# Attention in an LSH attention and MoE kernel: the transposes of the exponentials placed singly between score and value products

### What is the reference?

```python
q_bucket, k_bucket = ...            # 6 sign bits of q @ proj and of k @ proj
mask = q_bucket[:, :, :, None] == k_bucket[:, :, None, :]
scores = scale * np.matmul(q, k.transpose(0, 1, 3, 2))
scores = np.where(mask, scores, -1000000000.0)
attn = np.exp(scores - np.max(scores, axis=-1, keepdims=True))
attn = attn / (np.sum(attn, axis=-1, keepdims=True) + 1e-09)
x = np.matmul(attn, v)              # batch 2, heads 8, 768 positions, head size 64
...
x = (silu(xn @ w_gate) * (xn @ w_val)) @ w_out       # xn: x normalised; 1536 tokens of 512
...
out[do_compute] = xc + gate_w * (np.maximum(xc @ w1[e], 0.0) @ w2[e])    # 8 experts
```

### What does the change do?

The transposes of a unit's exponentials move from step u+1 to step u+2. There they no longer stand in two threes behind the second half of the scores, but singly: between the products of the first half of the scores and of the values, at the head of the step. The preparation step that stood between scores and values now comes behind them. The programs of the other engines are not changed. `prepare`, `BEFORE`, `AFTER` and the waits are as before.

```diff
--- before.py
+++ after.py
@@ -656,48 +656,60 @@
                                   ident_b[:, :], start=True, stop=True)
                 m.then_inc(s_prep)
 
-        def scores(u, step):
+
+        def score_product(u, step, n):
             h, j = divmod(u, NB)
             s = h % 2
             bank, half = (0, 0) if u % 2 == 0 else (1, 1)
             half = half if step == 0 else 1 - half
-            if j == 0 and step == 0:
-                pe.wait_ge(s_prep_act, n_copy(h, QT1))
-                if h == 0:
-                    pe.wait_ge(s_first_lh_out, 2)
-                else:
-                    pe.wait_ge(s_swap[s], n_swap(h))
-            if u >= 2 - step:
-                pe.wait_ge(s_masked, u - 1 + step)
-            o = score_ps[:, bank + half, 0:HALF]
-            keys = k_hl[:, s, half * HALF:(half + 1) * HALF]
-            pe.matmul(o, q_lh[:, s, j * P:(j + 1) * P], keys, start=True, stop=False)
-            pe.matmul(o, q_hl[:, s, j * P:(j + 1) * P], keys, start=False, stop=True).then_inc(s_score)
-
-        def transpose_exps(u, half):
-            if half == 0:
-                pe.wait_ge(s_exp, u + 1)
-            if u >= 1:
-                pe.wait_ge(s_et_lo, 2 * (u - 1) + half + 1)
-            for i in range(HB):
-                c = half * HALF + i * P
-                m = pe.transpose(et_ps[:, half, i * P:(i + 1) * P], exps[:, u % 3, c:c + P], ident[:, :])
-            m.then_inc(s_et)
-
-        def values(g, part):
+            if n == 0:
+                if j == 0 and step == 0:
+                    pe.wait_ge(s_prep_act, n_copy(h, QT1))
+                    if h == 0:
+                        pe.wait_ge(s_first_lh_out, 2)
+                    else:
+                        pe.wait_ge(s_swap[s], n_swap(h))
+                if u >= 2 - step:
+                    pe.wait_ge(s_masked, u - 1 + step)
+            m = pe.matmul(score_ps[:, bank + half, 0:HALF], (q_lh, q_hl)[n][:, s, j * P:(j + 1) * P],
+                          k_hl[:, s, half * HALF:(half + 1) * HALF], start=(n == 0), stop=(n == 1))
+            if n == 1:
+                m.then_inc(s_score)
+
+        def scores(u, step):
+            score_product(u, step, 0)
+            score_product(u, step, 1)
+
+
+        def transpose_block(u, half, i):
+            if not 0 <= u < UNITS:
+                return
+            if i == 0:
+                if half == 0:
+                    pe.wait_ge(s_exp, u + 1)
+                if u >= 1:
+                    pe.wait_ge(s_et_lo, 2 * (u - 1) + half + 1)
+            c = half * HALF + i * P
+            m = pe.transpose(et_ps[:, half, i * P:(i + 1) * P], exps[:, u % 3, c:c + P], ident[:, :])
+            if i == HB - 1:
+                m.then_inc(s_et)
+
+
+        def value_product(g, part, n):
+            if not 0 <= g < GROUPS:
+                return
             h = g // 2
-            if part == 0:
+            i, low = 2 * part + n // 2, n % 2
+            if part == 0 and n == 0:
                 pe.wait_ge(s_et_lo, 2 * (g * GROUP + GROUP))
                 pe.wait_ge(s_split, n_split(h, "v"))
                 if g >= 1:
                     pe.wait_ge(s_ov, g)
                 else:
                     pe.wait_ge(s_vec_out, 1)
-            for i in (2 * part, 2 * part + 1):
-                for n, et in enumerate((et_hi, et_lo)):
-                    m = pe.matmul(o_ps[:, 0:HALF], v_split[:, h % 3, i], et[:, g % 2, i],
-                                  start=(i == 0 and n == 0), stop=(i == NB - 1 and n == 1))
-            if part == 2:
+            m = pe.matmul(o_ps[:, 0:HALF], v_split[:, h % 3, i], (et_hi, et_lo)[low][:, g % 2, i],
+                          start=(i == 0 and low == 0), stop=(i == NB - 1 and low == 1))
+            if part == 2 and n == 3:
                 m.then_inc(s_pv)
 
         def turn_group(g):
@@ -741,26 +753,33 @@
         scores(0, 1)
         for u in range(LOOPS):
             h, j, g, part, prepare = loop_at(u)
+
             if u + 1 < UNITS:
-                scores(u + 1, 0)
+                score_product(u + 1, 0, 0)
+            transpose_block(u - 2, 0, 0)
+            if u + 1 < UNITS:
+                score_product(u + 1, 0, 1)
+            transpose_block(u - 2, 0, 1)
+            value_product(g, part, 0)
+            transpose_block(u - 2, 0, 2)
+            value_product(g, part, 1)
+            transpose_block(u - 2, 1, 0)
+            value_product(g, part, 2)
+            transpose_block(u - 2, 1, 1)
+            value_product(g, part, 3)
+            transpose_block(u - 2, 1, 2)
             if prepare and BEFORE[j] is not None:
                 prep_head(h + 1, BEFORE[j])
-            if 0 <= g < GROUPS:
-                values(g, part)
             if j == 5 and token_step(h, j) is not None:
                 transpose_tokens(0, token_step(h, j), prep_space(("tokens", token_step(h, j))))
             if u + 1 < UNITS:
                 scores(u + 1, 1)
-            if 0 <= u - 1 < UNITS:
-                transpose_exps(u - 1, 0)
             if prepare and AFTER[j] is not None:
                 prep_head(h + 1, AFTER[j])
             if j == 3 and token_step(h, j) is not None:
                 transpose_tokens(0, token_step(h, j), prep_space(("tokens", token_step(h, j))))
             if part == 0 and 0 <= g - 1 < GROUPS - 1:
                 turn_group(g - 1)
-            if 0 <= u - 1 < UNITS:
-                transpose_exps(u - 1, 1)
             if u == 1:
                 pe.wait_ge(s_vload, 2 * DMA)
                 pe.transpose(o_ps[:, 0:2 * KD], vectors_raw[:, :], ident[0:2 * KD, 0:2 * KD]).then_inc(s_vec)
```

### What does the profiler show before the change?

The page is one execution under the profiler, slowest core; times in us unless marked ns, Lnnn a source line. Parts: engine busy times, 40 slices in busy tenths (PEclk is TensorE's granted clock), DMA queues, the critical chain, the costliest instruction groups (busy, mean ns, idle before and its releaser), DMA issues.

```text
span 701.8 us, 12587 instructions
## 1 busy us (share of the span) xinstructions
PE 681.6 (97%) x4127; PEld 622.4 (89%) x4127; DVE 574.2 (82%) x1079; ACT 458.7 (65%) x935; POOL 273.2 (39%) x475
## 2 busy tenths in 40 slices
PE   7999999999999998799999999999999999999997
PEld 6899999999999987799999988989999988788886
DVE  5999999999899998997667799666667766699994
ACT  4888888889888879845454446434343445477881
POOL 6455555545755586683232232132222002013211
PEclk9999999999999999999999999999999998999999
DMA  4031231314031000312221221611033437789991
GB/s 137 25 101 38 89 89 26 91 53 151 24 91 25 23 24 1 121 54 67 91 61 61 61 90 61 238 63 61 31 91 103 141 128 250 294 298 377 380 335 36
DMA packets 43716, 78.60 MB, mean 112 GB/s; under 512 B 3961, under 2 KB 22401, under 8 KB 43648
## 3 DMA queue, kind: packets, MB, share of 16 engines
q1 hardware_dynamic: 42064, 73.89, 32.1%
q0 software_dynamic: 1280, 3.65, 1.5%
q10 hardware_dynamic: 304, 0.20, 0.1%
HBM read 63.99 MB, written 8.39 MB: 103 GB/s over the span
## 4 chain that ended last, share of the span: by engine, by line
PE 57%; DVE 4%; ACT 2%; issue 2%; POOL 0%; POOLq 0%; ACTq 0%; DVEq 0%
PE psum L793 23%; PE psum L814 14%; PE psum L941 6%; PE psum L981 6%; PE psum L834 1%; PE psum L879 1%; PE psum L958 1%; DVE w_split L1357 1%; PE psum L698 1%; PE psum L825 1%; ACT x_ops L1053 1%; DVE x_ops L1333 1%; ACT exps L1032 1%; PE psum L684 1%; DVE tokens L1450 0%
## 5 line engine op out<-in xcount | busy, mean ns | idle before, releaser
L793 PE MATMUL psum<-x_ops,w_split 128*128 128x384 f32 x1008 | 187.5, 338 | 5.6 <-DVE u L1450 1.6
L793 PEld LDWEIGHTS psum<-x_ops,w_split 128*128 128x128 f32 x1008 | 176.2, 188 | 12.9 <-DVE tokens L1450 2.2
L1357 DVE TENSOR_TENSOR w_split<-weight_raw,w_split 128x512 fp32r<-128x512 f32 (+1 forms) x158 | 138.8, 915 | 0.9 <-ACT w_split L1066 0.9
L1066 ACT CAST w_split<-weight_raw 128x512 fp32r<-128x512 f32 (+1 forms) x158 | 107.5, 726 | 17.2 <-PE psum L814 17.2
L1025 ACT CAST et_hi<-psum 128x384 fp32r<-128x384 f32 x192 | 87.8, 493 | 31.1 <-PE psum L684 30.8
L1307 DVE CUSTOM_DVE_ANT_0 masked<-psum,penalty 128x768 f32<-128x768 f32 x96 | 91.4, 952 | 15.9 <-DVE penalty L1298 7.6
L1316 DVE TENSOR_TENSOR et_lo<-psum,et_hi 128x384 fp32r<-128x384 f32 x192 | 97.3, 547 | 5.3 <-ACT et_hi L1025 4.6
L1032 ACT ACTIVATE exps<-masked,row_bias 128x768 f32<-128x768 f32 x96 | 91.7, 956 | 5.9 <-DVE row_bias L1307 5.9
L684 PE MATMUL psum<-ident,exps 128*128 128x128 f32 x576 | 92.2, 274 | 2.5 <-DVE et_lo L1316 2.0
L814 PE MATMUL psum<-w_split,act_hi 128*128 128x512 f32 x288 | 90.8, 396 | 0.0
L1700 POOL TENSOR_TENSOR weight_raw<-weight_raw 128x256 f32<-128x256 f32 x24 | 19.4, 807 | 156.2 <-DVE w_split L1357 87.4
(11 more groups left out here) (196 smaller groups left out, 1272.8 us busy)
## 6 DMA issues: line engine op xcount, KB each, us to landing
weight_raw<-in_moe_w_dram SPq DMA_DIRECT2D x46, 512.0 KB, 5.4
weight_raw<-in_moe_w_gate_dram SPq DMA_DIRECT2D x12, 512.0 KB, 3.5
weight_raw<-in_moe_w_val_dram SPq DMA_DIRECT2D x12, 512.0 KB, 3.6
weight_raw<-in_moe_w_out_dram SPq DMA_DIRECT2D x12, 512.0 KB, 3.6
q_lh<-q_hl SPq DMA_DIRECT2D x30, 192.0 KB, 2.9
xs<-in_moe_w_dram SPq DMA_DIRECT2D x9, 512.0 KB, 5.6
raw_more<-in_moe_w_dram SPq DMA_DIRECT2D x9, 512.0 KB, 5.5
v_raw<-in_v_dram SPq DMA_DIRECT2D x8, 384.0 KB, 4.6
```

What stands on the lines that cost most here:

```text
L793: m = pe.matmul(psum[:, bank_of(at), 0:HALF], weight(i + of_sums, part)[:, w], x_ops[:, n, x_part, kk], start=(n in (0, 1, 4) and kk == 0 ...
L1066: act.copy(weight(i, 0)[:, cols], raw_of(i)[:, cols]).then_inc(s_hi)
L1357: dve.tensor_tensor(weight(i, 1)[:, cols], raw_of(i)[:, cols], weight(i, 0)[:, cols].bitcast(f32), ALU.subtract).then_inc(s_lo)
```

### How fast was the old version?

| | |
|---|---|
| time, median of 3 runs | 702.82 us (701.71 to 706.12) |
| profiled execution | 703.59 us, span 701.8 us |
| TensorE (PE) busy | 681.6 us, 97% |
| VectorE (DVE) busy | 574.2 us, 82% |
| ScalarE (ACT) busy | 458.7 us, 65% |
| GpSimd (POOL) busy | 273.2 us, 39% |
| granted TensorE clock | 0.992 of full speed |

### Did it help?

Slower: a run takes 7.3% more time than it did.

| | before | after |
|---|---|---|
| time, median | 702.27 us (701.55 to 706.12) | 753.58 us (751.69 to 759.59) |
| ratio | | 1.0726 (95%: 1.069 to 1.0763) |
| span of the profiled execution | 701.8 us | 750.0 us |
| TensorE busy | 681.6 us, 97% | 697.3 us, 93% |
| first product of the expert layers starts | 281.0 us | 331.2 us |

Both kernels execute 12587 instructions. All of the loss lies ahead of the expert layers: they begin 50.2 us later, and from there to the end the kernel after takes 418.8 us against 420.8 us.

A forecast was written before the change was run, and what follows sets the result against it. TensorE was taken to set the pace in attention, busy all of the time from 60 to 100 us. A direct gain of about 0 and +37 us of waits, on 702.27 us before, gave 740 us, range 722 to 755.

The forecast's parts named there:

- the main mechanism: In attention, each value group's first product waits for ScalarE's late copy of the group before; TensorE stalls 1.15 to 1.2 us.
- The size of that wait: In attention, thirty of the 31 groups' waits for the group's copy, at 1.23 us, give +37 us.
- the other group's end of a head: Preparation on TensorE is longer, about 1.7 us, but ScalarE has one more copy, about 0.4 us: stall 1.25 us.
- The step that fell short: In attention, the mask on VectorE, now behind later splits, adds little that the stall doesn't cover; no size given.
- The direct effect of single placing: On TensorE in attention, a lone transpose after a product costs the same 0.11 us as in a row: gain about 0.
- strongest counter-case: In attention products hide each transpose, saving 0.05 us or more on 576, few stalls remain: 690 us; chance of faster 0.05.

### Why was the prediction right, and where its sum fell short?

The prediction was 740 us with a range of 722 to 755, slower for sure enough; 753.58 us were measured, a ratio of 1.0726 to the kernel before. The direction and the main mechanism were right. The size was not: 37 us of added time were forecast and 51 measured, so that the result lies 1.4 us below the upper end of the range, and two of the four executions (755.44 and 759.59 us) lie above it. That it fell inside is in part luck. Point by point:

**The main cause.** After the change the last transpose of a step stands behind the fourth value product, and ScalarE, whose program did not change, begins its series with the split of just those transposes. The copy of a finished value group stands last in that series, behind exponentials and prepared copies that don't depend on the transposes, and the next group's first value product needs it early in the next step. TensorE waits at each group: 33.2 us of gaps before value products, 3.1 us before the change. It was shown by moving that one copy on ScalarE ahead of the other work: 732.8 us in place of 753.58, with 2.2 us of such gaps. Moving the transposes ahead of the value products instead, with all else as in the kernel after, gave 712.32 us.

**The size of that wait** was foretold as 30 stalls of 1.23 us, 37 us. The series on ScalarE, from the last transpose to the end of the group's copy, was carried over from the trace before as 2.52 us and took 2.46; TensorE's own work in that time was foretold as 1.4 us and took 1.42. Their difference, 1.12 us by the prediction's own figures, is less than the 1.15 to 1.2 us that it wrote down, and it gave no term for the rest; the trace has 0.15 us from the copy's end (103.64) to the product's start (103.79), and the gap came out at 1.19 us. At the other group's end of a head the forecast was 1.25 us, and TensorE was held for 1.32: 0.87 us before the value product and, earlier in the same step, 0.45 us before query transposes. The 13 gaps of this kind sum to 5.8 us; with the 33.2 us before value products that is 39 us against 37, or 36 when the 3.1 us of the kernel before are taken off. This term was right to a tenth.

**The step that fell short** is the claim that what else comes late, with the masks as its example, adds little that the stall doesn't cover. Gaps before score products, which wait for the masks, grew from 2.3 to 6.8 us. Gaps before other preparation and group transposes grew from 0.2 to 4.3 us: ScalarE's copies of the next head's preparation and of the normalised tokens stand behind the late splits too, and they free the two banks into which TensorE prepares. Gaps before transposes of the exponentials fell by 1.2 us. Together this is some 7 us that the sum put at nothing. The copies were shown to matter: with the prepared copy of the last step moved ahead of the splits, besides the group's copy, the time went from 732.8 to 718.93 us, and the gaps before query transposes and before the bf16 transposes of the preparation were gone. Part of these waits does lie in the shadow of the wait for the group's copy: the query transposes stand in the same step, ahead of it, and what they take it need not take. So removing one lengthened the other: with the group's copy alone moved, the gaps before query transposes rose from 5.8 to 10.9 us.

**The direct effect of single placing** was foretold as zero, with a strongest counter-case in which it saves 0.05 us a transpose. It saves nothing: 0.288 us for a transpose and a product, against 0.283 to 0.286 us when they stand in rows. With the transposes back in threes at the same place the kernel took 747.62 us, and 3.4 of the 6 us are shorter waits for the group's copy. The price of single placing is an estimate of 1 to 3 us.

**What stays open.** The gaps account for 43.2 us (52.8 less 9.6) and single placing for 1 to 3 us, of the 50.2 us by which the expert layers begin later. The last part of attention, from the last score product to the first expert product, takes 11.8 us where it took 10.2; these 1.6 us are in the gaps already. The other 4 to 6 us were not assigned. The kernel with both copies moved (718.93 us) is still 15.5 us slower than the kernel before (703.45 us); 8.9 us of gaps before transposes of exponentials, for splits on VectorE, and 6.3 us before score products, for masks, are seen there, and what would remove them was not tried. The change also moved a preparation step from ahead of the value products to behind them. No experiment moved it back; since the kernel with all transposes ahead of the value products keeps it there and takes 712.32 us, it and all else left in that kernel cost at most 9 us.

**How busy time misled.** TensorE's busy time rose by 15.7 us without one more instruction. The single placing is not the reason: with the transposes in threes at the same place it is 698.0 us, as high as the 697.3 us of the kernel after. The waiting is: the profile shows the matmul ahead of a wait at its full length, so that of the 1.19 us gap before the value product only 0.95 us are shown as idle. Of 43.2 us of added gaps 32.5 us are shown as idle time. What single placing does raise is the busy time of the transposes' own row on the page, from 92.2 to 154.4 us for the same 576. The Trainium skill, Perfetto Trace Analysis, section Identifying the Most-Contended Engine, says that busy share of matmuls is not a good measure of how close a kernel is to its limit and names the share of weight loads as one to use instead. Here the trace agrees: in 60 to 100 us the matmuls' busy time fell by 9% (40.00 to 36.27 us), that of weight loads by 18% (38.77 to 31.72), and the work done by 16% (300 to 252 matmuls).

### What carries over to other kernels?

When work is moved on one engine, write down for each engine with an unchanged program where in its step it first waits for the moved work, and what stands behind that wait; the independent work behind it is delayed too, and all who wait for it. If the first engine is saturated, compare for each such handover the time of the series with the work that engine has left in between: a difference of one microsecond in each third step was worth 33 us here. When one such wait is removed, expect the next in line to take part of the gain: here 21 us came back of the 33 that the wait had taken.

### What did the runs show of the hardware?

A float32 transpose of 128 x 128 cost TensorE nearly the same alone between products of 384 columns as in a row: 0.11 us from start to start (0.288 us for a transpose and a product, 0.174 for a product in a row), so the neighbours hid none of it. Alternating was dearer by 0.002 to 0.005 us a transpose. The sum of busy time rose (681.6 to 697.3 us) in a kernel where TensorE did the same work with more waiting.

The Trainium skill, Perfetto Trace Analysis, section Matmuls, advises to rotate independent groups of matmuls through PSUM banks so that the copy out of one overlaps the next group's products. This kernel keeps all value groups in one bank, and the wait for the copy out of it makes up nearly all of the 33.2 us above. A second bank for them was not tried; all eight banks are in use (three for scores, two for transposed exponentials, two for preparation, one for values), so another use would have to give one up.
